# Output stage: high and low weights side by side in one 512-column matmul, halves of the sum added afterwards

## The edit

Of the three matmuls of a group, the two with the high activations become one: its moving operand is the high and the low weights side by side (256 + 256 columns), and its result fills the whole bank of 512 columns. The third (low activations, high weights) accumulates in the second half of the bank. The copies out of PSUM and the combines run over both halves (512 columns), into tiles twice as wide. A new VectorE instruction per quarter (`fold`) adds the two halves, and the store waits for it. As the tiles lie elsewhere now, the first unit's copy of P5 also waits for one store of the stage before.

```diff
-                ("s1_4", [P, 256], F32, 87 * KIB),
-                ("s2_4", [P, 256], F32, 88 * KIB),
-                ("s5_4", [P, 256], F32, 89 * KIB),
-                ("c21_4", [P, 256], F32, 90 * KIB),
+                ("s1_4", [P, 2, 256], F32, 87 * KIB),
+                ("s2_4", [P, 2, 256], F32, 89 * KIB),
+                ("s5_4", [P, 2, 256], F32, 91 * KIB),
+                ("c21_4", [P, 2, 256], F32, 93 * KIB),
...
+        def wide(pair_of_banks):
+            return pair_of_banks[:, 0, :].rearrange("p (a c) -> p a c", a=2)
...
         # store_out
-                if c == "21":
-                    sp.wait_ge(*c21_taken(n))
-                else:
-                    sp.wait_ge(s_comb, comb(n, c))
+                sp.wait_ge(s_fold, folded(n, c))
...
         # out_product
-                        for b, a in PARTS:
-                            mm = pe.matmul(dst[:, 0, 0:256], s[:, b, 2 * c + kt, :], w[:, a, cols],
-                                           start=(i in STARTS and c == kt == a == b == 0),
-                                           stop=(c == 3 and kt == 1 and b == 1),
-                                           skip_group_check=i not in STARTS)
+                        pe.matmul(dst[:, 0, :], s[:, 0, 2 * c + kt, :], w[:, :, cols],
+                                  start=(i in STARTS and c == kt == 0), stop=False, skip_group_check=True)
+                        mm = pe.matmul(dst[:, 0, 256:512], s[:, 1, 2 * c + kt, :], w[:, 0, cols],
+                                       start=False, stop=(c == 3 and kt == 1), skip_group_check=True)
...
         # ScalarE: each of the four copies of a unit, for example
-                        act.activation(s1_4[:, :], PA[n % 2][:, 0, 0:256], ACT.Copy).then_inc(s_snap, 1)
+                        act.activation(s1_4[:, :, :], wide(PA[n % 2]), ACT.Copy).then_inc(s_snap, 1)
...
                     if i - 1 == P5:
+                        if vis == 0:
+                            act.wait_ge(s_st[3], 16 * n)
...
         # VectorE: each of the three combines of a unit, for example
-                        combine(n, "22", s5_4[:, :], PA[n % 2][:, 0, 0:256])
+                        combine(n, "22", s5_4[:, :, :], wide(PA[n % 2]))
...
+            def fold(n, c):
+                if c == "21":
+                    dve.wait_ge(*c21_taken(n))
+                else:
+                    dve.wait_ge(s_comb, comb(n, c))
+                acc = {"11": s1_4, "12": s2_4, "22": s5_4, "21": c21_4}[c]
+                dve.tensor_tensor(acc[:, 0, :], acc[:, 0, :], acc[:, 1, :], ALU.add).then_inc(s_fold, 1)
...
         # out_unit of VectorE, behind the split of each step
+                    if i == 1 and vis > 0:
+                        fold(n - 1, "21")
+                    if i - 1 == P2:
+                        fold(n, "11")
+                    if i - 1 == P7:
+                        fold(n, "22")
+                    if i - 1 == P3:
+                        fold(n, "12")
```

More of the change, by code:

```diff
@@ L276, in build @@
         s_e = sem("s_elu_result")
+        s_fold = sem("s_halves_added")
         s_c21 = [sem(f"s_c21_taken{n}") for n in range(1, 5)]
@@ L373, in mid_cell, with folded @@
             return 3 * i + t
+        FOLDS = ("11", "22", "12", "21")
+        def folded(n, c):
+            return 4 * (n - FIRST4) + FOLDS.index(c) + 1
+        def wide(pair_of_banks):
+            return pair_of_banks[:, 0, :].rearrange("p (a c) -> p a c", a=2)
         def out_cell(i, c):
@@ L578, in store_out @@
                 th, fh = QUARTERS[c]
-                if c == "21":
-                    sp.wait_ge(*c21_taken(n))
-                else:
-                    sp.wait_ge(s_comb, comb(n, c))
+                sp.wait_ge(s_fold, folded(n, c))
                 row = (2 * (n - FIRST4) + th) * TT
                 src = {"11": s1_4, "12": s2_4, "22": s5_4, "21": c21_4}[c]
-                sp.dma_start(out[row:row + TT, 256 * fh:256 * fh + 256], src[:, :]).then_inc(
+                sp.dma_start(out[row:row + TT, 256 * fh:256 * fh + 256], src[:, 0, :]).then_inc(
                     s_st[NAMES.index(c)], 16)
@@ L1231, in out_unit @@
                         act.wait_ge(s_st[3], 16 * (n - 1))
-                        act.activation(c21_4[:, :], PA[(n - 1) % 2][:, 0, 0:256], ACT.Copy).then_inc(s_c21[3], 1)
+                        act.activation(c21_4[:, :, :], wide(PA[(n - 1) % 2]), ACT.Copy).then_inc(s_c21[3], 1)
                     if i - 1 == P1:
@@ L1241, in out_unit @@
                         act.wait_ge(s_st[2], 16 * n)
-                        act.activation(s2_4[:, :], PA[n % 2][:, 0, 0:256], ACT.Copy).then_inc(s_snap, 1)
+                        act.activation(s2_4[:, :, :], wide(PA[n % 2]), ACT.Copy).then_inc(s_snap, 1)
                     if i - 1 == P5:
@@ L1245, in out_unit @@
                         act.wait_ge(s_st[1], 16 * n)
-                        act.activation(s5_4[:, :], PB[:, 0, 0:256], ACT.Copy).then_inc(s_snap, 1)
+                        if vis == 0:
+                            act.wait_ge(s_st[3], 16 * n)
+                        act.activation(s5_4[:, :, :], wide(PB), ACT.Copy).then_inc(s_snap, 1)
                     m = ITEMS * vis + i + 4
@@ L1280, in _ @@
             act.wait_ge(s_st[3], 16 * (UNITS - 1))
-            act.activation(c21_4[:, :], PA[(UNITS - 1) % 2][:, 0, 0:256], ACT.Copy).then_inc(s_c21[3], 1)
+            act.activation(c21_4[:, :, :], wide(PA[(UNITS - 1) % 2]), ACT.Copy).then_inc(s_c21[3], 1)
         @block.vector
@@ L1529, in out_unit @@
                     if i - 1 == P2:
-                        combine(n, "11", s1_4[:, :], PC[:, 0, 0:256])
+                        combine(n, "11", s1_4[:, :, :], wide(PC))
                     if i - 1 == P7:
-                        combine(n, "22", s5_4[:, :], PA[n % 2][:, 0, 0:256])
+                        combine(n, "22", s5_4[:, :, :], wide(PA[n % 2]))
                     if i - 1 == P3:
-                        combine(n, "12", s2_4[:, :], PB[:, 0, 0:256])
+                        combine(n, "12", s2_4[:, :, :], wide(PB))
                     m = ITEMS * vis + i + 4
@@ L1569, in _ @@
                 out_unit(n)
+            fold(UNITS - 1, "21")
 _INS = ["q", "k", "v", "g_norm", "moe_w_gate", "moe_w_val", "moe_w_out", "moe2_w_in", "moe2_w_out"]
```

## The program it belongs to

```python
kv = np.einsum('bhsd,bhse->bhde', k, v)
o = np.einsum('bhsd,bhde->bhse', q, kv)
x = o / np.sqrt(np.mean(o * o, axis=-1, keepdims=True) + 1e-06) * g_norm
x = x.transpose(0, 2, 1, 3).reshape(4608, 512)
x = (1 / (1 + np.exp(-(x @ w_gate)))) * (x @ w_val) @ w_mid     # w_gate, w_val 512 x 1536
h = x @ w_in                                                    # 512 x 2048
out = np.where(h > 0, h, np.exp(np.minimum(h, 0)) - 1) @ w_out  # 2048 x 512
```

## Baseline

| what | before |
|---|---|
| median of 3 runs | 1703.28 us (1703.05 to 1709.16) |
| profiled execution, its own time | 1700.83 us |
| its span | 1698.7 us |
| TensorE matmul, busy | 1639.0 us (96%), 10920 matmuls |
| VectorE, busy | 1198.8 us (71%) |
| ScalarE, busy | 819.1 us (48%) |
| output stage's matmuls (L963) | 3024, 364.8 us busy, from 1324.7 us on |

### Profiler output for the unedited kernel

How to read it: one execution, slowest core, us unless ns; L and a number is a source line. 1 busy time by engine, 2 the same in 40 slices (tenths; PEclk the granted TensorE clock), 3 DMA queues, 4 the chain that set the end, 5 groups by cost and what they waited for, 6 DMA issues and landing times.

```text
span 1698.7 us, 27990 instructions
## 1 busy us (share of the span) xinstructions
PE 1639.0 (96%) x10920; PEld 1613.1 (95%) x10920; DVE 1198.8 (71%) x1429; ACT 819.1 (48%) x1251; POOL 181.7 (11%) x185
## 2 busy tenths in 40 slices
PE   6996999999999999999999999999999899999999
PEld 5776999999999999999999999999999799999999
DVE  5777888887588754777777666776765676766764
ACT  6664555554455443444444444554454444444443
POOL 6564222220022100000000000000000000000000
PEclk9998999999999999999999999999999999999999
DMA  9993488878788456554333754423329833333341
GB/s 279 283 293 130 161 309 314 311 292 318 257 302 313 175 180 228 206 226 142 137 137 140 284 193 140 149 105 138 139 103 347 300 128 125 125 124 125 133 145 55
DMA packets 194745, 339.35 MB, mean 200 GB/s; under 512 B 13376, under 2 KB 149568, under 8 KB 194624
## 3 DMA queue, kind: packets, MB, share of 16 engines
q1 hardware_dynamic: 194624, 337.69, 56.6%
HBM read 191.89 MB, written 145.75 MB: 199 GB/s over the span
## 4 chain that ended last, share of the span: by engine, by line
PE 75%; DVE 6%; ACT 4%; issue 4%; DMA 2%; SPq 1%; POOL 0%; ACTq 0%; DVEq 0%; POOLq 0%
PE pair L898 38%; PE pair L963 21%; PE pair L931 15%; DVE s L1393 3%; DVE e L1498 2%; ACT e L1187 1%; DMA u_elu<-s 1%; ACT s L1206 1%; ACT e L1223 1%; ACT e L1218 1%; DMA wreg<-weight_items 1%; DMA weight_items<-out_w 0%; ACT s L1197 0%; ACT ring L1083 0%; SPq L493 0%
## 5 line engine op out<-in xcount | busy, mean ns | idle before, releaser
L898 PE MATMUL pair<-ring,wreg 128*128 128x384 f32 x5040 | 887.7, 337 | 25.5 <-ACT s L1206 15.5
L898 PEld LDWEIGHTS pair<-ring,wreg 128*128 128x128 f32 x5040 | 879.7, 189 | 32.6 <-ACT s L1206 20.9
L963 PE MATMUL pair<-wreg,ring 128*128 128x256 f32 x3024 | 364.8, 284 | 6.6 <-DMA wreg<-weight_items 6.6
L963 PEld LDWEIGHTS pair<-wreg,ring 128*128 128x128 f32 x3024 | 364.6, 193 | 6.8 <-DMA wreg<-weight_items 6.8
L1393 DVE TENSOR_TENSOR s<-s,pair 128x768 f32<-128x768 f32 (+1 forms) x252 | 210.7, 836 | 179.4 <-PE pair L898 144.3
L931 PE MATMUL pair<-ring,wreg 128*128 128x384 f32 x1512 | 262.2, 334 | 0.0
L931 PEld LDWEIGHTS pair<-ring,wreg 128*128 128x128 f32 x1512 | 262.1, 188 | 0.0
L1317 DVE TENSOR_TENSOR ring<-raw,ring 128x1024 fp32r<-128x1024 f32 (+1 forms) x162 | 180.7, 1134 | 112.3 <-ACT ring L1093 97.3
L1187 ACT ACTIVATE e<-e 128x768 f32<-128x768 f32 x72 | 61.0, 847 | 185.9 <-DVE e L1498 185.9
L1093 ACT ACTIVATE ring<-raw 128x1024 fp32r<-128x1024 f32 x108 | 111.8, 1051 | 55.7 <-DVE raw L1351 41.3
L1317 DVE TENSOR_TENSOR ring<-sum,ring 128x768 fp32r<-128x768 f32 (+1 forms) x90 | 92.3, 1038 | 30.2 <-ACT ring L1093 13.5
(11 more groups left out here) (98 smaller groups left out, 1475.5 us busy)
## 6 DMA issues: line engine op xcount, KB each, us to landing
wreg<-weight_items SPq DMA_DIRECT2D x98, 512.0 KB, 6.8
raw<-u_elu SPq DMA_DIRECT2D x36, 1024.0 KB, 7.4
u_gated<-ub SPq DMA_DIRECT2D x144, 192.0 KB, 2.8
u_elu<-s SPq DMA_DIRECT2D x72, 384.0 KB, 2.4
weight_items<-out_w SPq DMA_DIRECT2D x50, 512.0 KB, 4.6
weight_items<-out_x SPq DMA_DIRECT2D x48, 512.0 KB, 4.7
x_raw<-x_attention SPq DMA_DIRECT2D x48, 384.0 KB, 5.2
raw_k<-u_gated SPq DMA_DIRECT2D x6, 2304.0 KB, 8.4
```

What stands on the lines that cost most here:

```text
L898: mm = pe.matmul(dst[:, g, 0:NT], w[:, a, cols], ring[:, slot, b, kt, :], start=(i in STARTS and kt == a == b == 0), stop=(kt == 1 and a = ...
L963: mm = pe.matmul(dst[:, 0, 0:256], s[:, b, 2 * c + kt, :], w[:, a, cols], start=(i in STARTS and c == kt == a == b == 0), stop=(c == 3 and ...
```

## A guess before measuring

TensorE was taken to bound the output stage. From 1703.3 us, 14.5 us for 1008 removed matmuls came off and 1.3 us for the wait for weights and the tail went on: 1690.1 us, range 1685.5 to 1698.

## Measured

Run time stayed within half a per cent, down by 0.49%.

| what | before | after |
|---|---|---|
| median of 14 runs each | 1703.95 us (1702.59 to 1709.16) | 1695.28 us (1689.96 to 1704.06) |
| ratio to before | | 0.9951, 95% interval 0.9935 to 0.9966 |
| profiled execution, its own time and span | 1700.83 us, 1698.7 us | 1701.62 us, 1699.8 us |
| output stage, first matmul to last, in that trace | 371.1 us | 365.6 us |

The change is faster by 8.3 us by the ratio (5.8 to 11.1 us). The profiled execution of after doesn't show that in its span: its output stage begins at 1330.7 us instead of 1324.7 us, though all work ahead of it is the same. In the fourteen traces of this study, all with the same work up to there, the stage begins between 1322.9 and 1332.8 us.

What follows compares the result with a forecast made beforehand.

Steps and rivals of the forecast that it cites:

- the 0.7 us at the end: After the last matmul: the last copy and last addition lie behind it and add 0.7 us.
- TensorE bounds the output stage: Output stage from 1365 us: TensorE busy for all of 331 us, 2760 matmuls of 256 columns at 119.9 ns each.
- The gain is the fixed part of a matmul: Output stage: 1008 fewer matmuls, same columns, each saving the part that doesn't grow with columns; 13.3 to 16.2 us.
- the line: TensorE matmul time by columns: 119.9 ns at 256, 171.8 at 384, carried on to 223.7 at 512; a group 343.6.
- The upper figure: Output stage: 16.1 ns per removed matmul, from three at 359.7 ns becoming 343.6 ns; 16.2 us over 1008.
- About 0.6 us of the first unit go into the wait for weights: First output unit: about 42 pairs run ahead of the second wait for weights, and their 0.6 us are lost there.
- VectorE's additional work makes no new wait: Output stage: VectorE gets about 2.2 us more per unit, rising to some 84% of 19.3 us, without a new stall.
- the "22" combine: Output unit: VectorE's combine ends at 1510.1, TensorE needs it about 1511.8; 1.7 us of slack against 0.2 us more.
- The strongest counter-case: Output stage: 512-column matmuls 20 ns above the line each, giving about 1710 us; slower overall was given 0.05.

## Review

### Why the forecast was right in direction and too large

The forecast was 1690 us, a gain of 13.2 us on the 1703.3 us known then; the change brought 8.3 us (5.8 to 11.1 us) and a median of 1695.28 us against 1703.95. The cause of the gain is that 1008 of 3024 matmuls, each with a fixed cost of 13.3 ns, are gone from a stage in which TensorE never waits after its first unit. The main cause of the shortfall, as the traces show it, is that the remaining two matmuls of a group, of 512 and 256 columns in turn, ran in the slower of two rhythms: 353.3 ns a group in all three traces of the change, where 346.7 ns is what the same instructions also do. 17 units of 56 groups at 6.7 ns are 6.3 us saved; at the fast rhythm they would be 12.7 us. The median lies within the forecast range of 1685.5 to 1698 us, and that is partly luck: the slow rhythm of the traces, with the 0.7 us at the end, would give 1698.3 us, at the range's upper edge.

Point by point:

- *TensorE bounds the output stage.* Right. It was busy for all of 331 us of the stage before and after. With the three narrow matmuls put back under wide copies and added halves, the kernel took 1.0007 of the time before (0.9992 to 1.0022), so what moved the time is TensorE's own work, within that interval.
- *The gain is the fixed part of a matmul, 13.3 to 16.2 us in all, entered as 14.5.* The mechanism is right, and the term was mis-sized: the traces show 6.3 us. 14.5 us are 14.4 ns a group; of the 8.2 us between, 6.3 are the slow rhythm, 1.0 the reading of the line, and 0.8 the first unit, which gained nothing (0.6 of them stood in the forecast as a term of their own). The upper figure had a small error of reading: 291 matmuls of 384 columns counted in 50 us gave 171.8 ns, but such a count includes those that only reach into the stretch. Over the whole stage of the middle product, 262.2 us of busy time over 1512 matmuls give 173.4 ns, and their starts lie 173.3 ns apart:

```profile
L931 PE MATMUL pair<-ring,wreg 128*128 128x384 f32 x1512 | 262.2, 334 | 0.0
```

  With 120.0 ns for 256 columns and 173.3 for 384, the fixed part is 13.3 ns and a group comes to 346.7 ns, not 343.6. The larger part was not in any row of before: the line from 256 to 384 columns was measured on streams of one width, and the change makes a stream of two widths in turn. There the group is 346.7 or 353.3 ns. Equal widths behaved by the line, once settled: 226.7 ns for 512 columns, 120.0 for 256.
- *About 0.6 us of the first unit go into the wait for weights.* Right in kind, and somewhat more: the first unit gained nothing at all. It took 28.55 us before and 29.36, 28.85 and 31.25 us in three traces of the change. What TensorE waits for there are transfers, and fewer matmuls don't bring them sooner: it went on 21.9 us after the stage's start before, and 22.5, 22.4 and 23.9 us after it with the change. The one trace of before was a short one: with three narrow matmuls in a group, two other kernels took 28.91 and 31.00 us for this unit. These are the stretches of the change about that wait (us, busy us and matmuls, granted clock, DMA share, GB/s):

```profile
1340.00:1350.00 10.00, 5.74 (x32) 1.00 1.04 410
1350.00:1360.00 10.00, 6.78 (x28) 0.66 0.53 183
1360.00:1370.00 10.00, 10.00 (x59) 1.00 0.46 160
```

  TensorE stood still for 7.3 us within the first two of them. The granted clock fell to its lower level, 1.2 GHz, while it stood idle, and stayed there for 6.8 us, so that its mean in the second is 0.66; in the other executions these were 6.8 or 10.2 us. Of the 2.4 us between the shortest and the longest first unit of the change, 1.2 us are a further wait for weights and about 1.0 us (an estimate) is the clock: TensorE worked 5.1 instead of 3.1 us at the lower level, where its distances are 427 and 213 ns.
- *VectorE's additional work makes no new wait.* Right. It rose to 81% of the time in the stage (84% were forecast), and the nearest deadline, the "22" combine, kept 1.1 us of its 1.7. Additions left out changed nothing in the stage: 353.3 ns a group still.
- *0.7 us more at the end.* Right. The last copy takes 0.61 us instead of 0.38, and the last addition 0.43 us behind it:

```profile
1696.61 0.61 ACT c L1288
1697.21 0.02 issue
1697.24 0.43 DVE c L1539
```

- *The strongest counter-case was that 512 columns don't follow the line, for their two runs or the full bank.* The instinct was good and the reasons wrong; a group took 9.7 ns more than the forecast's line (353.3 against 343.6 ns) and not 20. With 256 columns read in two runs of 128 a matmul took 120.0 ns as before. With TensorE made to stop once per unit, 8 of 17 units were slow with two runs and 12 of 17 with adjacent columns. With the matmuls of equal width put in a row, none of 34 units was slow in two traces, at 349.2 ns a group; that kernel took 0.9926 of the time before (0.9907 to 0.9945), the lowest ratio measured here, though its interval overlaps the change's.

What the traces account for is less than what was measured: 6.3 us from 17 units, less 0.3 to 2.7 us in the first unit and 0.7 us at the end, leave 2.9 to 5.3 us, and the interval begins at 5.8 us. Part of the gap may be the first unit, as the one trace of before had a short one. Executions of the change in the fast rhythm would close the rest, each with 6.3 us more; none was traced, so this is argued and not shown.

Open: what decides between the rhythms, and in what share of the change's executions the fast one occurs. In the kernels without added stops the rhythm settled when TensorE's clock rose to 2.4 GHz, in mid-stream, after its long wait. Three traces of three show the slow one for the change, the two traces with adjacent columns and the one with narrow copies the fast one. That is chance, or it comes from the moment of the rise, and not from the layout alone: in the two executions with an added stop at each unit, whose work up to there was the same, this rise brought the fast rhythm with two runs of columns and the slow one with adjacent columns. The spread of the whole time (1689.96 to 1704.06 us) is wider than the 6.3 us between the rhythms, and the stage's start alone varies by 10 us between traces.

The Trainium skill, in TensorE: Matmul & The Clock Gate, section Back-to-back issue gap, gives columns over 2.4 GHz plus 2.5 ns for an isolated matmul, and about 131 ns for 512 columns in a stream with weight loads. This case's traces disagree with the second: with a weight load for each, 512 columns settle at 226.7 ns. They show no isolated matmul; in their streams the fixed part is 13.3 ns and not 2.5, at 256, 384 and 512 columns. By the 2.5 ns, an estimate from that page, removing 1008 matmuls would have saved 2.5 us, where 5.8 to 11.1 us were measured.

### What to carry to other kernels

Where TensorE is never idle, merging matmuls that share a stationary operand saves the fixed part of each matmul removed, here 13.3 ns, and the engines that then handle wider results cost nothing until they miss a deadline. Take that fixed part from long stretches of one shape, and be wary of carrying it to a stream of mixed shapes: look at start-to-start distances, since a steady beat of three groups can hide 6.7 ns a group. Keeping equal widths together, where the accumulation allows any order, makes the time certain rather than best: 349.2 ns here, between 346.7 and 353.3. Judge such a thing from several executions, and don't count gains in a unit that waits for a transfer.

### What was unexpected of the hardware

- Two steady rhythms of the same instructions, 346.7 and 353.3 ns for 512 and 256 columns, each of which lasts for hundreds of groups without an interruption. A stop of about a microsecond between units was enough for a new choice, and so was the clock's rise from 1.2 to 2.4 GHz without any stop.
- Matmuls of one width kept one distance throughout: 120.0 ns (256 columns, also in two runs of 128), 173.3 ns (384), 226.7 ns (512, from the sixth in a row on); the first ones after a change of width to 512 take up to 236 ns.
- Executions of kernels that are alike up to 1320 us reach their output stage at times 10 us apart.
